# Routed experts: the first product with the weights standing and the tokens moving, its weights loaded for each slot

### What does this kernel compute?

```python
def _moe2_ref(x, w_gate, w_output_gate, w1, w2):
    logits = x @ w_gate
    e_idx = np.argmax(logits, axis=1)
    ...
    gate_w = probs[np.arange(N), e_idx]
    eom = 1.0 / (1.0 + np.exp(-(x @ w_output_gate)))
    for e in range(E):
        mask = e_idx == e
        ...
        h = np.maximum(x[mask] @ w1[e], 0.0)
        ye = h @ w2[e]
        out[mask] = gate_w[mask, None] * eom[mask, e, None] * ye
    return out
```

### Which lines change?

The w1 product stands w1 in blocks of 128x128 and moves the 128 gathered tokens, so that h comes out turned; the relu writes it straight to `expert_h_T`, and the turns of h and their copies are gone. SyncE loads w2 alone for each expert. ScalarE's queue loads w1 for every slot from slot 2 on, into one of two places, after the relu of the slot that used the place. Slot 1's token numbers are now summed on chip as slot 0's were, and both lead gathers come earlier among the table's writes. The first table ids are loaded after all 18 writes, and the lead slots' scaling waits for them.

```diff
+        def first_weights(place):
+            return WALL[:, place * HALF_W:place * HALF_W + KD * FE].rearrange("p (k f) -> p k f", k=KD)
+        def first_place(sl):
+            return 0 if sl < 2 else (sl + 1) % 2
...
-            load_expert(expert_at(0), 0)
+            leading = expert_at(0)
+            sp.dma_start(first_weights(0), w1_v[leading]).then_inc(w1_loaded[0], 16)
+            load_second(leading, 0)
...
-            sp.wait_ge(s["experts_loaded"], 32)
+            sp.wait_ge(s["experts_loaded"], 16)
             sp.wait_ge(s["dense_filled"], y_fill(NT - 1))
-            load_expert(expert_at(1), 1)
+            sp.wait_ge(gathered[2], 16)
+            load_second(expert_at(1), 1)
...
+            def gather_lead(sl):
+                pool.wait_ge(s["lead_ids_ready"], sl + 1)
+                pool.indirect_dma_start(
+                    out=XG[:, sl, :], out_offset=None, in_=y_dram[0:EARLY * P, :],
+                    in_offset=bass.IndirectOffsetOnAxis(ap=lead_ids[:, sl:sl + 1], axis=0),
+                    bounds_check=EARLY * P - 1, oob_is_err=False).then_inc(gathered[sl], 16)
+            for t in range(2, 5):
                 write_table(t)
...
+            gather_lead(0)
+            for t in range(5, 11):
+                write_table(t)
+            gather_lead(1)
+            for t in range(11, EARLY):
                 write_table(t)
...
-            pool.wait_ge(s["table_written"], 16 * (EARLY + 1))
-            load_ids(1, 1, lead_addr)
-            load_ids(0, 0, lead_addr)
-            gather(1, 1, 0, EARLY * P)
             pool.wait_ge(s["rows_ready"], 2)
             for t in LAST:
                 write_table(t)
+            pool.wait_ge(s["table_written"], 16 * (NT + 1))
+            load_ids(0, 0, lead_addr)
+            load_ids(1, 1, lead_addr)
...
             def relu(sl, half):
                 act.wait_ge(s["eh_done"], sl * 2 + (half + 1))
-                wait(act, s["ehT_done"], (sl - 1) * 2 + (half + 1))
-                nc.scalar.activation(HH[:, half * 512:(half + 1) * 512], SPB[:, half, :], ACT.Relu).then_inc(s["relu_done"], 1)
+                wait(act, s["slot_done"], sl)
+                nc.scalar.activation(HT[:, half * 4:half * 4 + 4, :].rearrange("p a n -> p (a n)"), SPB[:, half, :],
+                                     ACT.Relu).then_inc(s["relu_done"], 1)
+            def load_first(sl, place):
+                e = act.value_load(w1_i[0:1, bass.ds(sl, 1)], min_val=0, max_val=E - 1)
+                act.dma_start(first_weights(place), w1_v[e]).then_inc(w1_loaded[place], 16)
             def scale_y(sl, a, a2, turn):
                 act.wait_ge(s["slot_done"], sl + 1)
-                if turn is not None:
+                if turn is None:
+                    act.wait_ge(ids_loaded[a], 16)
+                else:
                     act.wait_ge(out_stored[a2], turn * 16)
...
             for sl in range(5):
                 relu(sl, 0)
                 relu(sl, 1)
+                if sl > 0:
+                    load_first(sl + 2, first_place(sl))
                 scale_y(sl, sl % 4, sl % 2, None if sl < 2 else sl // 2)
+                if sl == 0:
+                    act.wait_ge(s["table_ready"], 1)
+                    load_first(2, 1)
...
+            def pick_lead(sl):
+                link(V.tensor_tensor(LOH[:], lead_pos[:, sl, :].unsqueeze(2).to_broadcast(by_place),
+                                     place_r[:].unsqueeze(1).to_broadcast(by_place), ALU.is_equal))
...
+            pick_lead(0)
             link(V.tensor_tensor(offset[:], counted, base[:], ALU.add))
+            lead_numbers(0)
+            pick_lead(1)
+            lead_numbers(1)
...
             copy_xT(0)
             late_rows()
-            copy_hT(0, 0)
-            copy_hT(0, 1)
+            share_slots()
             copy_xT(1)
-            share_slots()
...
-                for kd in kds:
-                    last = MM(SPB[:, half, :], XGT[:, kd, :], weights(expert, kd * FE + half * 512),
-                              start=kd == 0, stop=kd == KD - 1)
...
+                wait(pe, s["relu_done"], sl * 2 + (half - 1))
+                w = first_weights(place)
+                for f in range(half * 4, half * 4 + 4):
+                    for kd in range(KD):
+                        last = MM(SPB[:, half, f % 4 * P:f % 4 * P + P], w[:, kd, f * P:(f + 1) * P], XGT[:, kd, :],
+                                  start=kd == 0, stop=kd == KD - 1)
+                last.then_inc(s["eh_done"], 1)
...
-            def slot(sl, j, turn, more, lead=False):
...
-                first_product(sl, expert, 0, (0, 1, 2, 3))
-                if lead and sl == 0:
-                    late_counts()
-                first_product(sl, expert, 1, (0, 1))
-                turn_hidden(sl, 0)
-                first_product(sl, expert, 1, (2, 3))
-                second_product(sl, expert, (0, 1))
-                turn_hidden(sl, 1)
-                second_product(sl, expert, (2, 3, 4))
+            def slot(sl, j, turn, loaded, more):
...
+                first_product(sl, j, 0, loaded)
+                if j == 0:
+                    late_counts()
+                first_product(sl, j, 1, loaded)
+                second_product(sl, expert, 0)
                 if more:
                     transpose_x(sl + 1, (j + 1) % 4, turn)
-                second_product(sl, expert, (5, 6, 7))
-            transpose_x(0, 0, 0)
+                second_product(sl, expert, 1)
```

More of the change, by code:

```diff
@@ L196, in build @@
         place_r = sb("slot_places", [P, P])
-        lead_pos = sb("lead_places", [P, EARLY])
-        lead_ids = sb("lead_ids", [P, 1], I32)
+        lead_pos = sb("lead_places", [P, 2, EARLY])
+        lead_ids = sb("lead_ids", [P, 2], I32)
+        w1_i = sb("slot_w1", [P, SLOTS + 2], I32)
         slot_e = sb("slot_expert_id", [P, SLOTS + 2])
@@ L225, in build @@
         XGT = sb("x_gathered_T", [P, KD, P], stack=rt)
-        HH = sb("expert_h", [P, FE], stack=rt)
         HT = sb("expert_h_T", [P, FEB, P], stack=rt)
@@ L229, in build @@
         LOH = sb("lead_place_onehot", [P, EARLY, P], stack=rt)
-        LTOK = sb("lead_tokens", [P, P], stack=rt)
+        LTOK = sb("lead_tokens", [P, 2, P], stack=rt)
         SP = ctx.enter_context(nc.psum_tensor("score_banks", [P, 4 * 512], F32))
@@ L236, in build @@
         SPB = SP[:, :].rearrange("p (a n) -> p a n", a=4)
-        HTP = [HO[:, 1, :], MI[:, 0, :]]
         R16 = R[:, 0, :, :].rearrange("p a n -> p (a n)").rearrange("p (a n) -> p a n", n=P)
@@ L244, in build @@
                  "table_written rows_ready ids_cleared experts_loaded xgT_filled xgT_copied "
-                 "eh_done relu_done ehT_done ehT_copied slot_done y_scaled lead_ready lead_picked lead_summed lead_ids_ready tri_done oh_ready "
+                 "eh_done relu_done slot_done y_scaled lead_ready lead_picked lead_summed lead_ids_ready tri_done oh_ready "
                  "pe_waits pool_waits").split()
@@ L252, in build, with second_weights @@
         out_stored = [sem(f"out_stored{i}") for i in range(2)]
+        w1_loaded = [sem(f"w1_loaded{i}") for i in range(2)]
         gathered = [sem(f"gathered{i}") for i in range(4)]
         ids_loaded = [sem(f"ids_loaded{i}") for i in range(4)]
+        w1_v = w1.rearrange("e (k p) f -> e p k f", p=P)
+        w2_v = w2.rearrange("e (f p) n -> e p f n", p=P)
+        def first_weights(place):
+            return WALL[:, place * HALF_W:place * HALF_W + KD * FE].rearrange("p (k f) -> p k f", k=KD)
+        def second_weights(half):
+            return WALL[:, half * HALF_W + KD * FE:(half + 1) * HALF_W].rearrange("p (f n) -> p f n", f=FEB)
+        def first_place(sl):
+            return 0 if sl < 2 else (sl + 1) % 2
         block = ctx.enter_context(nc.Block())
@@ L295, in _, with load_second @@
             sp.dma_start(wout, w_out.rearrange("(f p) n -> p f n", p=P)).then_inc(s["ld_wout"], 16)
[L297 to L303, removed]
+            def load_second(e, half):
+                sp.dma_start(second_weights(half), w2_v[e]).then_inc(s["experts_loaded"], 16)
             def expert_at(place):
@@ L336, in _ @@
                     sp.wait_ge(s["slot_done"], last)
-                    sp.wait_ge(s["experts_loaded"], place * 32)
-                    load_expert(expert_at(place), half)
+                    sp.wait_ge(s["experts_loaded"], place * 16)
+                    load_second(expert_at(place), half)
             for i in range(2):
@@ L446, in _ @@
             late_product(LAST[1], 3)
-            for t in range(2, 9):
+            def gather_lead(sl):
[5 more added lines that the diff above has]
+            for t in range(2, 5):
                 write_table(t)
-            pool.wait_ge(s["lead_ids_ready"], 1)
+            pool.wait_ge(s["ids_cleared"], 1)
             for i in range(2):
                 pool.wait_ge(y_stored[i], 16 * (EARLY // 2))
[L452 to L456, removed]
+            gather_lead(0)
```

(130 more changed lines are left out.)

### What did one profiled run look like?

How to read it: one execution, slowest core, us unless ns; L and a number is a source line. 1 busy time by engine, 2 the same in 40 slices (tenths; PEclk the granted TensorE clock), 3 DMA queues, 4 the chain that set the end, 5 groups by cost and what they waited for, 6 DMA issues and landing times.

```text
span 1287.4 us, 17520 instructions
## 1 busy us (share of the span) xinstructions
PE 1209.9 (94%) x5748; PEld 775.6 (60%) x5749; DVE 853.7 (66%) x1716; ACT 621.7 (48%) x1032; POOL 559.3 (43%) x625
## 2 busy tenths in 40 slices
PE   2558999999999999999999999998899999999996
PEld 1436858858758668577687586774444444444443
DVE  7999998899999999999989998072211111111110
ACT  3455776775866867767758768341011111111110
POOL 2544664564765755745647656235311211111120
PEclk9967999999999999999999999998899999999998
DMA  9000011100011000010100000017142344404000
GB/s 358 16 9 17 9 50 38 30 9 18 19 38 50 20 25 2 25 38 21 58 18 9 18 1 1 18 68 190 60 166 72 119 166 157 151 30 159 18 2 0
DMA packets 31626, 73.03 MB, mean 57 GB/s; under 512 B 5658, under 2 KB 5658, under 8 KB 31040
## 3 DMA queue, kind: packets, MB, share of 16 engines
q1 hardware_dynamic: 25984, 62.43, 14.1%
q0 software_dynamic: 5568, 9.65, 2.5%
HBM read 64.55 MB, written 11.45 MB: 59 GB/s over the span
## 4 chain that ended last, share of the span: by engine, by line
PE 78%; POOL 9%; issue 5%; ACT 3%; DVE 2%; DMA 2%; POOLq 0%; ACTq 0%; SPq 0%
PE dense_banks L992 16%; PE dense_banks L1148 13%; PE score_banks L1129 13%; PE dense_banks L1003 12%; PE score_banks L942 5%; PE small_banks L981 5%; POOL probs L389 3%; PE score_banks L954 3%; POOL h_T L409 2%; ACT probs L520 2%; PE score_banks L1044 1%; POOL probs L399 1%; POOL slot_table L428 1%; PE score_banks L936 1%; PE small_banks L978 1%
## 5 line engine op out<-in xcount | busy, mean ns | idle before, releaser
L713 DVE MAX8 tops<-scores_left 128x8 f32<-128x576 f32 x432 | 304.9, 748 | 0.0
L389 POOL TENSOR_TENSOR probs<-scores,probs 128x576 f32<-128x576 f32 x144 | 217.0, 1529 | 61.4 <-ACT probs L520 60.8
L992 PE MATMUL dense_banks<-x_T,weights 128*128 128x256 f32 x1024 | 234.8, 382 | 0.0
L1003 PE MATMUL dense_banks<-weights,h_T 128*128 128x512 f32 x512 | 233.0, 598 | 0.0
L715 DVE MATCH_REPLACE8 scores_left<-tops,scores_left 128x576 f32<-128x576 f32 x288 | 211.8, 743 | 0.0
L992 PEld LDWEIGHTS dense_banks<-x_T,weights 128*128 128x128 f32 x1024 | 190.1, 190 | 34.8 <-issue 11.1
L1148 PE MATMUL dense_banks<-weights,expert_h_T 128*128 (+1 forms) x400 | 185.7, 598 | 0.0
L1129 PE MATMUL score_banks<-weights,x_gathered_T 128*128 (+1 forms) x400 | 182.2, 598 | 0.9 <-DVE x_gathered_T L895 0.9
L1003 PEld LDWEIGHTS dense_banks<-weights,h_T 128*128 128x128 f32 x512 | 92.5, 190 | 102.2 <-issue 99.5
L900 DVE COPY expert_h_T<-dense_banks 128x512 f32<-128x512 f32 x25 | 17.3, 692 | 172.7 <-PE dense_banks L1139 172.7
L713 DVE MAX8 tops<-scores 128x8 f32<-128x576 f32 x144 | 101.5, 747 | 38.0 <-ACT scores L534 37.9
(11 more groups left out here) (181 smaller groups left out, 1469.7 us busy)
## 6 DMA issues: line engine op xcount, KB each, us to landing
weights<-in_moe_w SPq DMA_DIRECT2D x16, 2048.0 KB, 13.4
k_T<-in_k_T SPq DMA_DIRECT2D x16, 320.0 KB, 3.1
v_rows<-in_v_blocks SPq DMA_DIRECT2D x16, 320.0 KB, 3.2
y_rows<-y_rows_sb SPq DMA_DIRECT2D x18, 256.0 KB, 2.0
q_T<-in_q_tiles SPq DMA_DIRECT2D x16, 256.0 KB, 2.9
weights<-in_moe_w_in SPq DMA_DIRECT2D x1, 4096.0 KB, 17.3
weights<-in_moe_w_out SPq DMA_DIRECT2D x1, 4096.0 KB, 24.5
q_T_blocks<-in_q_mixed SPq DMA_DIRECT2D x2, 512.0 KB, 4.1
```

The source lines that it names most:

```text
L389: nc.gpsimd.tensor_tensor(ex, SS[:, u % 3, i, :], ex, ALU.subtract).then_inc(s["masked_done"], 1)
L713: V.max(top, src).then_inc(s["tops_done"], 1)
L992: last = MM(HO[:, f % 2, 0:BT], win[:, kd, f * P:(f + 1) * P], XT[:, m % 2, kd, :], start=kd == 0, stop=kd == KD - 1)
L1003: last = MM(HO[:, t, :], HS[:, f, t * P:(t + 1) * P], wout[:, f, :], start=f == 0, stop=f == NF - 1)
```

### How long did it take before?

| | before |
|---|---|
| median of three runs | 1287.65 us (1285.42 to 1288.11) |
| profiled execution, own time | 1289.0 us |
| its span | 1287.4 us |
| granted TensorE clock, mean | 0.976 of full speed |
| TensorE (PE) busy | 1209.9 us, 94% of the span |
| VectorE (DVE) busy | 853.7 us, 66% |
| ScalarE (ACT) busy | 621.7 us, 48% |
| GpSimd (POOL) busy | 559.3 us, 43% |
| HBM read, written | 64.55 MB, 11.45 MB |

### Faster or slower?

Run time went down by 1.7%.

The changed kernel took 1265.2 us (median of four, 1262.79 to 1266.52) against 1287.53 us before (four runs): 0.9827 of the time, 95% interval 0.9811 to 0.9843, 22.3 us less. The forecast was 1265 us, between 1260 and 1273.

A forecast was written before the change was run, and what follows sets the result against it. The prediction took TensorE's instructions to bound each expert slot and waits to bound the lead: 1287.65 us less 14 for 23 cheaper slots and 9 for the lead gives about 1265 us, between 1260 and 1273.

The forecast's parts named there:

- The slot: Expert stage, TensorE: each slot saves 0.88 - 0.27 = 0.61 us and lasts about 14.4; 14 us over 23 slots.
- the two turns of h: Each expert slot on TensorE: both turns go, 0.44 us each.
- the product in its new form: Each slot's first product: 64 instructions of 128 columns take 7.14 us, 0.27 more than 16 of 512.
- The loads of w1: Expert stage: every later w1 has about 21 us from relu to use, over the 13.4 it takes to land.
- The slow way out: Expert stage: loads miss their 21 us by about 3, 23 slots cost 22 us more, 1300 us; chance of slower 0.06.
- The lead: Time up to slot 2: slot 1's rows come without the table, slot 2 starts at 918 to 924, 9 us taken.
- The ids of slot 0: Before slot 2: first scaling waits for ids landing near 909 us, and ScalarE holds slot 1's relu behind it.
- slot 2's w1: Before slot 2: issued near 911 us, lands within 13.4 us.

### Why was the prediction right?

The main cause is that TensorE does less in every slot. The expert stage was bound by TensorE alone, and a slot went from 15.05 to 14.45 us: 22 slots that took 331.1 us take 318.0, TensorE busy for all of it in both. Over the 23 slots behind the lead that is 13.8 us. The rest of the 22.3 us measured, about 8.5, is put down to the lead, the time up to slot 2.

**The slot.** The prediction took 0.88 us away for the two turns of h and added 0.27 us for the product in its new form, priced from a place in the kernel that already had that form (32 instructions in 3.57 us); it gave 14 us for 23 slots. The new first product measured 7.14 us, to the digit the price forecast, and the sum was 13.8. With the new lead put into the kernel before, and everything else left as it was, the time was 1277.14 us, and the new product on top of that gave 1265.2: 11.9 us by the times (the kernel before took 1287.84 and 1287.53 us beside them). The trace gives the same 0.6 us for each of the two slots of the lead, 1.2 in all, which counts in the lead below.

**The loads of w1.** The prediction gave each load about 21 us and expected it to land in 13.4. They landed in 7.7 to 11.0 us (median 8.1). Without the 23 loads the slots lasted as long (22 in 318.1 us), and the time was 1261.59 us: the 48 MB cost 3.6 us by the medians, of which the traces show 2.1 in the lead, where slot 2's rows, gathered beside the first two loads, took 6.39 us to land and TensorE waited 1.88 us. The rest stays open. The slow way out that the prediction named, 1300 us for loads that come late, did not happen.

**The lead: size near, way partly wrong.** The prediction had slot 2 start at 918 to 924 us instead of 930.76 and took 9 us. The trace has it at 917.97; the times leave 8.5 us for it, the two traces 12.2 (from the last dense products to slot 2, 54.4 us before and 42.2 after). The lead alone, with the old products, was worth 10.7 us. The 12.2 add up from the rows of TensorE: before, 8.0 us of waits and 4.9 of instructions that ran slowly behind them, 6 us of it up to slot 0 and 7 at slot 1; after, 1.9 of waits, and 1.2 less work in the two slots. That the forecast's 9 lies near 8.5 is in part luck, since three steps behind it were wrong:

- The ids of slot 0 were to land near 909 us and hold slot 1's relu, and slot 2's w1 was to be issued near 911. ScalarE did wait for the ids, but scaled slot 0 at 904.49, issued that w1 at 905.41 (it landed in 9.0 us) and took slot 1's first relu at 905.97, while TensorE was in slot 1's first product until 908.56. The ids held nothing on TensorE; what ended last was slot 2's gather, 6.39 us beside two loads of w1.
- Slot 0's own waits were left out, and only slot 1's counted. Before, TensorE idled 2.04 and 0.87 us for slot 0's rows and their copy; after, their gather was issued at 876.65 instead of 882.38 and TensorE waited for neither.
- The clock was left out. Before, the granted clock of 28 us of the lead was 0.76 of full speed, and 0.50 right behind the waits (from 888.0 to 890.4 and from 910 to 911 us): the lower of its two levels, 1.2 GHz in place of 2.4. Eight instructions of slot 0 took 5.66 us; with the waits gone and the old products kept the same eight took 3.67, and the granted clock of that lead, as of the changed kernel's, was 1.00. The Trainium skill, "TensorE: Matmul & The Clock Gate", section "Loop structure matters more than you think", says that a long wait for a DMA between matmuls sends the array back to the lower clock; the traces of this case agree for the waits of 2.04 and 4.45 us, and behind one of 1.88 us it did not happen.

**The two parts do not add.** The product with the old lead was worth 18.9 us and the new lead with the old product 10.7, together 29.6, and both at once 22.3: on top of the new product the new lead gave only 3.4. The product part alone already shortened the old lead from 54.4 to 46.8 us, by more than the 1.2 us of its two cheaper slots: it loads w2 without w1 for the second expert, so 2 MB instead of 4 ran beside the table's writes, and slot 1's rows came 5 us sooner (905.19 instead of 910.19). That part of the gain can be had only once. Holding these 4 MB back in the kernel before made slot 1's wait vanish, but was worth only 2.9 us: a wait of 3.33 us appeared at slot 2, whose addresses VectorE had not worked out before 913.27. So the lead's gain is not owed to one edit. Slot 0's rows early, slot 1's rows without the table and few bytes beside the table's writes together left no wait before slot 2 in the run with the old products. What the addresses give by being early, and each of the others with the rest in place, was not run by itself, save the hold-back: without it the changed kernel took 0.9832 of before in place of 0.9827, which is not resolved. The Trainium skill, "DMA: Bandwidth & Descriptors", section "Issuing engines are not separate DMA queues", says that transfers interleave on the same 16 engines whichever engine starts them; this case agrees, since loads from SyncE's queue slowed GpSimd's writes, the last of the first 16 taking 8.77 us to land beside 4 MB, 6.21 beside 2 MB and 5.5 with the load held back.

What stays open is the exact size of the lead's share, 8.5 us by the times and 12.2 by one trace of each kernel. The traced execution of before was slower than its median and that of after faster, and the four of after lie 3.7 us apart; where the executions of one kernel differ was not seen, since each has one trace. Each half of the slot's saving was read from the trace and not run by itself.

### What carries over to other kernels?

Where one engine fills the whole stage, price a new form of its work from a place in the same trace that already has it, and let the load that it needs run beside it: 2 MB for every 14.45 us cost the steady slots nothing here, with a second place to land in. Swap which operand stands when the product then comes out as the next one needs it: the same float32 columns in pieces of 128 cost 4% more than in pieces of 512 (7.14 us against 6.87), and the turns that this saves were worth three times that. At the joint of two stages look at every wait in a row, and at the clock behind each: taking away slot 1's alone moved the stall to slot 2.

### What did the runs show of the hardware that I had not expected?

A wait of TensorE cost more than its own length, since the instructions behind it ran slower. Before, the 4.45 us wait for slot 1's rows was followed by six instructions in 4.61 us that take 2.74 at the full clock. In the kernel before with the second expert's load held back, a wait of 3.33 us was followed by six in 4.44 us. Behind the 1.88 us wait of the changed kernel (eight in 3.60 us) nothing ran slower. The length of the wait alone does not decide it: with the new product and the old lead a shorter wait, 1.46 us at slot 0, was followed by four transposes in 1.12 us that take 0.60 at the full clock. Ahead of that wait TensorE had done eight short gate instructions and idled 0.68 us before them:

```profile
885.84 1.06 PE L1056 MATMUL small_banks<-gate_weights,y_T 128*128 128x16 f32 x8 [0.68 <-ACT y_T L577]
888.37 1.12 PE L1094 MATMUL score_banks<-ident,x_gathered 128*128 128x128 f32 x4 [1.46 <-DMA x_gathered<-y_rows,lead_ids]
```
